# Attention, routed experts and a gated layer in one kernel: the first expert slot is closed at the ninth of twelve tiles

## The chip, the cores and the metric

The kernel runs on one core of a Trainium2 chip. The metric is the device time of one launch in microseconds, as the median of several runs. The profile is one further execution, taken by the hardware profiler.

## What is computed

The reference is cut to what matters here. All arrays are float32.

```python
# attention: 2 batches, 8 heads, 768 positions, head size 64; keys kept: the first n_global=8 and the last n_local=96
scores = scale * q @ k.T + bias(slope of the head, distance); masked; softmax; attn = a @ v
x = attn.transpose(0, 2, 1, 3).reshape(1536, 512)

# routed experts: every row goes to one of E = 8 experts
logits = x @ w_gate                       # 512 -> 8
e_idx = argmax(logits); gate_w = softmax(logits)[e_idx]; eom = sigmoid(x @ w_output_gate)
for e in range(8):
    mask = e_idx == e
    out[mask] = gate_w * eom[e] * (relu(x[mask] @ w1[e]) @ w2[e])     # 512 -> 1024 -> 512

# gated layer on the 1536 rows
return ((out @ w_a) * (out @ w_b)) @ w_out                            # 512 -> 1536 -> 512
```

## The kernel before, in words

The work has three stages, one behind the other on each engine. Five engines run five instruction streams that meet only at semaphores.

**Stage 1, attention and choice of the expert.** The 1536 rows are twelve tiles of 128. An iteration `it` covers two tiles in eight steps `j`, each step a pair of heads: scores on TensorE (line 589), bias and row maximum on VectorE (L1040), exponentials on ScalarE (L800), transposes of the probabilities (L612), values (L639). The rest of a tile lags behind by a set number of steps (`LAG_COPY` to `LAG_RANK`): the attention rows are transposed back (L623), multiplied by the two gates (L627), VectorE finds the expert (`choice`), TensorE counts the rows of each expert so far (`rank_ps`, L601 and L602), and VectorE turns that into a row number of `x_sorted` (L1050, L1086). `x_sorted` lies in HBM and has one region of rows for each expert. GpSimd sends the 128 rows of the tile there with one indirect DMA (`send`, L499). `stage1` writes the first iteration of each batch out and runs the other two in a loop with a register as index. SyncE loads q, k and v of tile t+2 when tile t has freed their buffers (`load_tile`), and fills the slots of `y_sorted` with zeros. The weights of expert 0 come in quarters of 512 KB (`load_quarter`, L459) and are split into a high and a low half in sixteen parts (`first_part`), ScalarE making the high one and VectorE the low one. After the last tile the count goes to VectorE (L650, L1111), which makes the table of slots (L1115 to L1135) and the order in which rows are fetched later (L1140 to L1146).

**Stage 2, experts.** A slot is 128 rows of `x_sorted` that belong to one expert. An expert has as many slots as its rows need. What lies behind the last row of an expert is filled with zeros from `pad_rows` (L326), four regions issued by SyncE and four by ScalarE. For a slot, SyncE loads the rows into `slot_x` (L387 for slot 0, L375 for the others), TensorE transposes them (L662), ScalarE and VectorE split the result into high and low (L834, L1167), TensorE multiplies by w1 (`slot_up`, 24 matmuls of 512 columns: three products, high by high, high by low, low by high, for each of four k and two halves), ScalarE applies relu (L842), TensorE transposes h (L700), the two split it (L852, L1172), and TensorE multiplies by w2 (`slot_down`, 24 matmuls). The order on TensorE is: up of slot s, transposes of x of slot s+1, down of slot s-1, transposes of h of slot s. The weights of the next expert are loaded whole (2 MB, called a piece: piece 2e is w1 of expert e, piece 2e+1 is w2) by GpSimd (L432) into one of two raw buffers, as soon as VectorE has made the low half of the piece before in that buffer, and they are split by ScalarE (L829) and VectorE (L1160) in two parts of 2048 columns. There is one `slot_x`: a load of the next rows waits until ScalarE has kept the two last columns of the ones before (`keep_tags`, semaphore `s_tag`). While the rows of slot 0 are awaited, `keep_warm` runs 40 matmuls that nothing uses.

**Stage 3, the gated layer.** Rows are fetched from `y_sorted` by indirect DMA (L535) in three chunks of 512, multiplied and stored at their home rows. The change leaves it as it is but for one wait of ScalarE ahead of it.

What sets the order around the change is the text of the streams: each engine executes in the order written, and each waits at its semaphores. The lines that matter in SyncE's stream are these, in the order in which they stand:

```python
sp.wait_ge(s_padi, 1)                      # the regions' ends are known
for e in range(E // 2): pad_rows(sp, e)
for par in range(2): sp.wait_ge(s_scat[par], 16 * (T // 2))      # all twelve tiles sent
sp.wait_ge(s_pads[0], 16)
sp.dma_start(slot_x[:], x_sorted[0:P, :]).then_inc(s_sx, 16)     # slot 0
for e in range(1, E): sp.wait_ge(s_pads[e], 16)
sp.wait_ge(s_table, 1)
```

## Time and profile before

| what | value |
|---|---|
| median of 3 runs | 663.74 us (662.46 to 667.11) |
| the profiled execution's own time | 662.79 us |
| span of its trace | 661.0 us |
| mean granted TensorE clock | 0.988 of full |
| TensorE matmul busy | 628.0 us, 95% |
| VectorE busy | 282.5 us, 43% |
| ScalarE busy | 259.7 us, 39% |
| GpSimd busy | 89.1 us, 13% |
| moved by DMA | 81.18 MB, mean 123 GB/s |

The span is the time from the first to the last instruction of the trace; 1.8 us of the execution's time lie around it. The busy time of TensorE holds 114 matmuls of `keep_warm` as well, and matmuls overlap by their pipelining, so that it says little on what could be saved. All times of the trace are microseconds from the start of the span.

### The profile page before, as it was taken

How to read it: one execution, taken by the hardware profiler on the slowest of the kernel's cores; microseconds unless marked ns; L12 is line 12 of the kernel's file. 1: busy time of each engine (PE TensorE's matmuls, PEld its weight loads, DVE VectorE, ACT ScalarE, POOL GpSimd, SP SyncE). 2: the span in 40 equal slices, each digit the busy share in tenths (PEclk: the TensorE clock that was granted, in tenths of full speed). 3: DMA queues.
4: the chain of work that ended last, by engine and by line, in shares of the span. 5: the costliest groups of instructions: out<-in, count | busy, mean ns of one | idle time of the engine just before them, and what ended most of it. 6: DMA issues, size and time to landing. Idle time of an engine off the chain costs nothing.

```text
span 661.0 us, 11258 instructions
## 1 busy us (share of the span) xinstructions
PE 628.0 (95%) x3421; PEld 513.5 (78%) x3422; DVE 282.5 (43%) x667; ACT 259.7 (39%) x489; POOL 89.1 (13%) x183
## 2 busy tenths in 40 slices
PE   8888988878999999999999999999999999999995
PEld 7666666676888888888787888888888888888883
DVE  6587888845445535545535511112111112211110
ACT  2576677606556556556635411114111114111112
POOL 3023423420010000000300500003100002000002
PEclk9999999988999999999999999999999999999998
DMA  7648876468476476476760400002100001000001
GB/s 220 203 139 227 240 208 199 134 224 286 160 233 234 170 241 232 162 252 224 283 225 33 128 0 1 1 0 81 47 0 0 0 0 64 0 0 0 0 0 63
DMA packets 37016, 81.18 MB, mean 123 GB/s; under 512 B 2944, under 2 KB 14336, under 8 KB 36608
## 3 DMA queue, kind: packets, MB, share of 16 engines
q0 software_dynamic: 12704, 52.46, 22.9%
q1 hardware_dynamic: 23712, 27.39, 14.2%
q10 hardware_dynamic: 576, 1.05, 0.5%
q8 instruction: 11, 0.18, 0.1%
q14 instruction: 13, 0.11, 0.0%
HBM read 65.37 MB, written 15.51 MB: 122 GB/s over the span
## 4 chain that ended last, share of the span: by engine, by line
PE 77%; DMA 7%; DVE 6%; issue 5%; ACT 2%; DVEq 1%; POOL 1%; SPq 1%; POOLq 0%; ACTq 0%
PE wide L672 13%; PE wide L674 13%; PE wide L673 13%; PE bank L672 8%; PE bank L674 8%; PE bank L673 8%; PE bank L589 3%; DMA v_own<-v_in 2%; DVE score L1040 2%; PE wide L572 2%; DMA slot_x<-x_sorted 2%; DMA raw<-wout_in 2%; PE wide L639 1%; PE wide L700 1%; PE bank L612 1%
## 5 line engine op out<-in xcount | busy, mean ns | idle before, releaser
L672 PE MATMUL wide<-ffn_xT,wbuf 128*128 128x512 f32 x288 | 112.0, 389 | 0.0
L673 PE MATMUL wide<-ffn_xT,wbuf 128*128 128x512 f32 x288 | 112.0, 389 | 0.0
L674 PE MATMUL wide<-ffn_xT,wbuf 128*128 128x512 f32 x288 | 112.0, 389 | 0.0
L1206 DVE TENSOR_TENSOR prod<-wide,a_sb 128x512 f32<-128x512 f32 x36 | 24.9, 691 | 194.1 <-ACT a_sb L900 194.1
L900 ACT ACTIVATE a_sb<-wide 128x512 f32<-128x512 f32 x36 | 21.5, 597 | 195.3 <-PE wide L674 195.3
L1160 DVE TENSOR_TENSOR wbuf<-raw,wbuf 128x2048 f32 (+1 forms) x36 | 80.9, 2289 | 33.4 <-ACT wbuf L829 33.4
L829 ACT ACTIVATE wbuf<-raw 128x2048 f32 (+1 forms) x36 | 66.9, 1907 | 14.1 <-issue 7.8
L673 PEld LDWEIGHTS wide<-ffn_xT,wbuf 128*128 128x128 f32 x288 | 54.1, 188 | 11.3
L672 PEld LDWEIGHTS wide<-ffn_xT,wbuf 128*128 128x128 f32 x288 | 54.1, 188 | 11.2
L674 PEld LDWEIGHTS wide<-ffn_xT,wbuf 128*128 128x128 f32 x288 | 54.1, 188 | 11.2
L800 ACT ACTIVATE prob<-score,negmax 128x256 f32<-128x256 f32 x96 | 47.8, 500 | 34.9 <-DVE negmax L1040 34.5
L672 PE MATMUL wide<-wbuf,slot_xT 128*128 (+1 forms) x128 | 52.0, 406 | 3.5 <-DVE slot_xT L1167 3.5
L672 PE MATMUL bank<-wbuf,slot_hT 128*128 (+1 forms) x128 | 51.5, 402 | 0.6 <-DVE slot_hT L1172 0.6
L674 PE MATMUL wide<-wbuf,slot_xT 128*128 (+1 forms) x128 | 50.5, 395 | 0.0
L673 PE MATMUL wide<-wbuf,slot_xT 128*128 (+1 forms) x128 | 50.4, 394 | 0.0
L674 PE MATMUL bank<-wbuf,slot_hT 128*128 (+1 forms) x128 | 50.1, 392 | 0.0
L673 PE MATMUL bank<-wbuf,slot_hT 128*128 (+1 forms) x128 | 49.9, 390 | 0.0
L546 POOL DMA_INDIRECT out<-out_sb,home x12 | 11.7, 971 | 262.2 <-ACT out_sb L921 260.4
L589 PE MATMUL bank<-k_sb,q_sb 64*128 64x256 f32 x192 | 34.3, 434 | 12.8 <-DVE negmax L1040 8.0
L1172 DVE TENSOR_TENSOR slot_hT<-wide,slot_hT 128x1024 fp32r<-128x1024 f32 x16 | 19.6, 1225 | 61.3 <-ACT slot_hT L852 61.3
L1040 DVE CUSTOM_DVE_ANT_0 score<-bank,bias 128x256 f32<-128x256 f32 x96 | 37.1, 422 | 18.4 <-PE bank L589 14.5
L672 PE MATMUL bank<-wbuf,prod_s 128*128 128x512 f32 x96 | 37.3, 389 | 0.0
(168 smaller groups left out, 1015.2 us busy)
## 6 DMA issues: line engine op xcount, KB each, us to landing
raw<-w_in POOLq DMA_DIRECT2D x13, 2048.0 KB, 9.9
raw<-w_in POOLq DMA_DIRECT2D x12, 512.0 KB, 5.0
raw<-wab_in POOLq DMA_DIRECT2D x3, 2048.0 KB, 9.2
k_sb<-k_in SPq DMA_DIRECT2D x12, 448.0 KB, 5.7
slot_x<-x_sorted SPq DMA_DIRECT2D x17, 257.0 KB, 2.7
y_sorted<-slot_y SPq DMA_DIRECT2D x16, 257.0 KB, 6.1
q_sb<-q_in SPq DMA_DIRECT2D x12, 256.0 KB, 4.6
v_own<-v_in SPq DMA_DIRECT2D x12, 256.0 KB, 3.0
```

What stands on the lines that cost most here:

```text
L572: nc.tensor.matmul(x_ps[:, 0:P], ones[:], ones[:], start=True, stop=True)
L589: last = nc.tensor.matmul(score_ps[e][:, 0:COLS], q_sb[rows, par, c, :], k_sb[rows, par, :, c, :], start=True, stop=True)
L672: nc.tensor.matmul(out, left[0], right[0], start=first, stop=False)
L673: nc.tensor.matmul(out, left[0], right[1], start=False, stop=False)
L674: return nc.tensor.matmul(out, left[1], right[0], start=False, stop=last)
L800: nc.scalar.activation(prob[:, x, :], score[:, x, :], ACT.Exp, bias=negmax[:, x:x + 1], scale=-1.0, accum_out=rowsum[:, par, 2 * c + e:2 * ...
L829: nc.scalar.activation(dst, src if len(dst.shape) == 2 else src.unsqueeze(1), ACT.Copy).then_inc(s_hi[m], 1)
L900: nc.scalar.activation(a_sb[:], ab_ps[f % 2][0], ACT.Copy).then_inc(s_ac, 1)
L1040: nc.vector.tensor_tensor_reduce(out=score[:, x, :], in0=score_ps[e][:, 0:COLS], in1=bias[:, variant, h, :], scale=-SCALE, scalar=-3.0 * M ...
L1160: last = V.tensor_tensor(low[..., o:o + PART], src if len(hi.shape) == 2 else src.unsqueeze(1), hi, ALU.subtract)
L1172: V.tensor_tensor(slot_hT[:, 1].rearrange("p k n -> p (k n)"), hT_ps[:], slot_hT[:, 0].rearrange("p k n -> p (k n)").bitcast(F32), ALU.sub ...
L1206: V.tensor_tensor(prod[:, f % 2, :], ab_ps[f % 2][1], a_sb[:], ALU.mult).then_inc(s_g, 1)
```

## The change

Slot 0 becomes the first 128 rows of expert 0 as they stand after nine tiles (`CLOSED = 9`). If fewer than 128 have been found by then, the place up to row 128 is left free: VectorE computes that number (`gap`), adds it to expert 0's running count so that later rows land behind row 128, and takes it out of the order at the end. For that case the number of possible slots grows by one (`MAX_SLOTS` 20 instead of 19), and the first 128 rows of `x_sorted` are zeroed at the start. SyncE loads slot 0 when nine tiles are sent. On TensorE the transposes of slot 0 and the first half of its up product stand among the last steps of stage 1, the second half and the transposes of h behind the count, and down of slot 0 ahead of up of slot 1. Slot 1 has a buffer of its own, `slot_x1`. The 40 matmuls of `keep_warm` are gone. Pieces 2 and 3 (expert 1) are both loaded in quarters in stage 1. Four of the `pad_rows` move from ScalarE to GpSimd. `stage1` is written out for all six iterations on TensorE, ScalarE and VectorE. ScalarE waits for the last store of `slot_y` ahead of stage 3, as buffers have new places.

```diff
-MAX_SLOTS = (NTOK - E) // P + E
+MAX_SLOTS = (NTOK + P - 1 - E) // P + E
+CLOSED = 9
...
+        slot_x1 = at("slot_x1", [P, ROW], F32, misc + 28 * KB)
...
+        PARTS_BEFORE = (0, 0, 3, 6, 10, 14, 16)
...
         def stage1(engine, steps, end=2 * BODY):
-            per = QT // 2
-            for b in range(B):
-                steps(b, b * per, range(BODY), True, b == 0, False)
-                with engine.Fori(b * per + 1, (b + 1) * per) as it:
-                    steps(b, it, range(BODY), False, False, False)
+            for it in range(T // 2):
+                steps(it // (T // 4), it, range(BODY), it % (T // 4) == 0, it == 0, False)
             steps(B - 1, T // 2 - 1, range(BODY, end), False, False, True)
...
# SyncE
+            for par in range(2):
+                sp.wait_ge(s_scat[par], 16 * ((CLOSED + 1 - par) // 2))
+            sp.dma_start(slot_x[:], x_sorted[0:P, :]).then_inc(s_sx, 16)
             sp.wait_ge(s_padi, 1)
             for e in range(E // 2):
                 pad_rows(sp, e)
             for par in range(2):
                 sp.wait_ge(s_scat[par], 16 * (T // 2))
-            sp.wait_ge(s_pads[0], 16)
-            sp.dma_start(slot_x[:], x_sorted[0:P, :]).then_inc(s_sx, 16)
-            for e in range(1, E):
+            for e in range(2):
                 sp.wait_ge(s_pads[e], 16)
             sp.wait_ge(s_table, 1)
             n = sp.value_load(table[0:1, 2 * SLOTS:2 * SLOTS + 1], min_val=E, max_val=MAX_SLOTS)
-            for s in (1, 2):
-                sp.wait_ge(s_tag, s)
-                load_slot(s)
+            load_slot(1, slot_x1, s_sx1)
+            for e in range(2, E):
+                sp.wait_ge(s_pads[e], 16)
+            sp.wait_ge(s_tag, 1)
+            load_slot(2, slot_x, s_sx)
...
# GpSimd
+            PACED = {2: ((1, 0),), 3: ((1, 1),), 4: ((1, 2),), 5: ((1, 3),), 6: ((2, 0),), 7: ((2, 1),),
+                     8: ((2, 2), (2, 3)), 9: ((3, 0), (3, 1)), 10: ((3, 2), (3, 3))}
+            for t in range(T):
+                if t:
+                    send(t - 1, (t - 1) % 2)
+                for n, i in PACED.get(t, ()):
+                    if n > 1 and i == 0:
+                        pool.wait_ge(s_first_lo[n - 2], FIRST_PARTS)
+                    load_quarter(n, i)
+                place(t, t % 2)
...
             send(T - 1, 1)
+            pool.wait_ge(s_padi, 1)
+            for e in range(E // 2, E):
+                pad_rows(pool, e)
...
-            pool.wait_ge(s_sx, 16)
-            for n in range(3, 2 * E + 2):
+            pool.wait_ge(s_sx1, 16)
+            for n in range(4, 2 * E + 2):
                 next_piece(n)
...
# TensorE
+            stage1(pe, steps, BODY + 3)
+            pe.wait_ge(s_sx, 16)
+            pe.wait_ge(s_scored, 2 * PAIRS * T)
+            transpose_x(slot_x)
+            steps(B - 1, T // 2 - 1, range(BODY + 3, BODY + 4), False, False, True)
+            pe.wait_ge(s_sxl, 1)
+            pe.wait_ge(s_first_lo[0], FIRST_PARTS)
+            up_half(0, *first_up)
+            steps(B - 1, T // 2 - 1, range(BODY + 4, 2 * BODY), False, False, True)
...
+            up_half(1, *first_up).then_inc(s_mm1, 1)
             pe.wait_ge(s_x, T)
-            with pe.Fori(0, 8):
-                keep_warm(5)
+            pe.wait_ge(s_rankc, T)
+            transpose_h(0)
...
+            down_part(range(6), *first_down)
+            pe.wait_ge(s_sx1, 16)
+            transpose_x(slot_x1)
+            down_part(range(6, KF1), *first_down).then_inc(s_mm2, 1)
             slot_up(1, second)
-            transpose_x(2)
-            slot_down(0, 0)
+            pe.wait_ge(s_sx, 32)
+            transpose_x(slot_x)
             transpose_h(1)
...
# ScalarE
+            stage1(act, steps, BODY + 4)
+            act.wait_ge(s_sx, 16)
+            split_x(0)
+            keep_tags(0, slot_x)
+            steps(B - 1, T // 2 - 1, range(BODY + 4, 2 * BODY), False, False, True)
             act.sem_inc(s_ys, 16)
+            convert(1, 0, wbuf[:, 1, 0, 0, :])
+            relu(0)
+            split_h(0)
             act.wait_ge(s_table, 1)
...
             convert(E + 1, 0, wbuf[:, 1, 0, 0, :])
+            act.wait_ge(s_ys, 16 * n + 16)
...
# VectorE, in the step that counts tile CLOSED - 1
+                        if tt == CLOSED - 1:
+                            V.tensor_scalar(gap[:, 0:1], closed_ps[:, 0:1], -1.0, float(P), ALU.mult, ALU.add).then_inc(s_gap, 1)
...
+                            V.tensor_scalar(gap[:, 0:1], gap[:, 0:1], 0.0, None, ALU.max).then_inc(s_skip, 1)
...
+                            V.tensor_scalar(gap[:, 1:2], gap[:, 0:1], -1.0, float(P), ALU.mult, ALU.add).then_inc(s_skip, 1)
+                            V.tensor_tensor(chosen_sum[0:1, 1 - par, 0:1], chosen_sum[0:1, 1 - par, 0:1].bitcast(F32),
+                                            gap[0:1, 0:1], ALU.add).then_inc(s_skip, 1)
+                            dve.wait_ge(s_skip, 3)
...
# VectorE, behind stage 1
+            split_x(0)                      # among the last steps
...
+            split_h(0)                      # behind the table, ahead of the order
...
+            convert(1, 0, wbuf[:, 1, 0, 0, :], wbuf[:, 1, 0, 1, :], parts=(0,))
             split_x(1)
-            split_h(0)
+            convert(1, 0, wbuf[:, 1, 0, 0, :], wbuf[:, 1, 0, 1, :], parts=(1,))
             convert(1, 1, wbuf[:, 1, 1, 0, :], wbuf[:, 1, 1, 1, :])
```

TensorE at the end of stage 1, before the change. The names behind `waits` are semaphores; `wide` and `bank` are accumulators, `ident` the identity of a transpose, and `ones` the operand of `keep_warm`.

```order
L601 MATMUL wide<-chosen,lower_r 128x8 [waits expert_chosen]
L602 MATMUL wide<-chosen_sum,ones_r 128x8
L623 MATMUL wide<-ident,oT 128x128 [waits x_made,attention_copied]
L623 MATMUL wide<-ident,oT 128x128 x3
L627 MATMUL wide<-wg,oT 128x32 [waits rank_copied]
L627 MATMUL wide<-wg,oT 128x32 x3
L601 MATMUL wide<-chosen,lower_r 128x8 [waits expert_chosen]
L602 MATMUL wide<-chosen_sum,ones_r 128x8
L650 MATMUL bank<-chosen_sum,ones_r 128x8 [waits expert_chosen]
L652 UNCONDITIONAL_BRANCH [waits x_made]
L572 MATMUL wide<-ones 128x128 x5
```

The same place after the change.

```order
L592 MATMUL bank<-ident,slot_x 128x128 [waits scores_biased,slot_x_loaded]
L592 MATMUL bank<-ident,slot_x 128x128 x3
L670 MATMUL wide<-chosen,lower_r 128x8 [waits expert_chosen]
L671 MATMUL wide<-chosen_sum,ones_r 128x8
L695 MATMUL wide<-ident,oT 128x128 [waits x_made,attention_copied]
L695 MATMUL wide<-ident,oT 128x128 x3
L701 MATMUL wide<-wg,oT 128x32 [waits rank_copied]
L701 MATMUL wide<-wg,oT 128x32 x3
L602 MATMUL wide<-wbuf,slot_xT 128x512 [waits first_w1_low,slot_xT_low]
L603 MATMUL wide<-wbuf,slot_xT 128x512
L604 MATMUL wide<-wbuf,slot_xT 128x512
```

The transposes of slot 0 now stand ahead of the count of tile 10, and twelve matmuls of its up product ahead of the count of tile 11.

SyncE at the end of its four `pad_rows`, before the change. `rows_filled_up` are the semaphores of the eight `pad_rows`, `x_scattered` those of the tiles sent.

```order
L326 DMA x_sorted<-zeros 128x514
L387 DMA slot_x<-x_sorted 128x514 [waits rows_filled_up0,x_scattered1,x_scattered0]
L391 TENSOR_LOAD table [waits rows_filled_up5,rows_filled_up6,rows_filled_up4,rows_filled_up7,rows_filled_up3,table_made,rows_filled_up2,rows_filled_up1]
L391 ISA x2
L374 TENSOR_LOAD table [waits slot_tags_kept]
L374 ISA x2
L375 ISA
L375 DMA slot_x<-x_sorted 128x514
```

The same place after the change. `slot_x_56` is `slot_x1`.

```order
L331 DMA x_sorted<-zeros 128x514
L398 TENSOR_LOAD table [waits rows_filled_up1,rows_filled_up0,table_made,x_scattered1,x_scattered0]
L398 ISA x2
L380 TENSOR_LOAD table
L380 ISA x2
L381 ISA
L381 DMA slot_x_56<-x_sorted 128x514
L380 TENSOR_LOAD table [waits rows_filled_up6,rows_filled_up5,rows_filled_up7,rows_filled_up4,slot_tags_kept,rows_filled_up3,rows_filled_up2]
L380 ISA x2
L381 ISA
L381 DMA slot_x<-x_sorted 128x514
```

Behind the pads, the first load was slot 0's and stood ahead of any load of the table; now it is slot 1's, and two loads of the table stand between the wait and its issue.

## Rows read from the trace of the kernel before

**Rows 1.** The page: span, busy time, and the stores of finished slots.

```profile
span 661.0 us, 11258 instructions
PE 628.0 (95%) x3421; PEld 513.5 (78%) x3422; DVE 282.5 (43%) x667; ACT 259.7 (39%) x489; POOL 89.1 (13%) x183
...
y_sorted<-slot_y SPq DMA_DIRECT2D x16, 257.0 KB, 6.1
```

**Rows 2.** Chain that ended last, 128 to 180 us: start, length, what.

```profile
138.27 5.63 DMA x_sorted<-x_cur,posi
143.96 4.34 DMA slot_x<-x_sorted
148.34 0.67 PE bank L662 x4
...
150.53 7.54 DMA slot_x<-x_sorted
...
160.47 0.49 PE wide L672
...
172.99 0.23 PE wide L672
```

**Rows 3.** TensorE in order of time: start, length, line, operation.

```profile
132.32 0.98 PE L627 MATMUL wide<-wg,oT 128*128 128x32 f32 x8
135.61 0.27 PE L601 MATMUL wide<-chosen,lower_r 128*128 128x8 f32 x1 [2.31 <-DVE chosen_sum L1011]
...
150.41 0.79 PE L672 MATMUL wide<-wbuf,slot_xT 128*128 128x512 f32 x1 [1.41 <-DVE slot_xT L1167]
...
165.79 0.39 PE L674 MATMUL wide<-wbuf,slot_xT 128*128 x1
```

**Rows 4.** One window of TensorE alone: busy, granted clock, DMA share, GB/s.

```profile
150.00:151.00 1.00, 0.59 (x1) 0.50 0.73 102
```

**Rows 5.** ScalarE and VectorE in order of time.

```profile
157.56 1.02 ACT L842 ACTIVATE slot_h<-wide 128x1024 f32<-128x1024 f32 x1 [4.23 <-PE wide L674]
158.80 0.60 ACT L834 ACTIVATE slot_xT<-bank 128x512 fp32r<-128x512 f32 x1 [0.22 <-PE bank L662]
...
141.23 0.15 DVE L1135 CAST table<-few 128x1 int32<-128x1 f32 x1
...
159.43 0.69 DVE L1167 TENSOR_TENSOR slot_xT<-bank,slot_xT 128x512 fp32r<-128x512 f32 x1 [3.38 <-ACT slot_xT L834]
160.82 1.23 DVE L1172 TENSOR_TENSOR slot_hT<-wide,slot_hT 128x1024 fp32r<-128x1024 f32 x1 [0.70 <-ACT slot_hT L852]
162.63 4.49 DVE L1160 TENSOR_TENSOR wbuf<-raw,wbuf 128x2048 fp32r<-128x2048 f32 x2 [0.58 <-ACT wbuf L829]
```

**Rows 6.** Issues by SyncE and GpSimd in order of time.

```profile
138.26 4.54 SPq L326 DMA_DIRECT2D x_sorted<-zeros  x4
...
156.35 0.79 POOL L432 DMA_DIRECT2D raw<-w_in  x1 [6.80 <-DVE wbuf L1160]
```

**Rows 7.** DMA, issued 156.0 to 157.2, then 160 to 161: count, KB, us to landing.

```profile
raw<-w_in POOLq DMA_DIRECT2D x1, 2048.0 KB, 8.8
...
slot_x<-x_sorted SPq DMA_DIRECT2D x1, 257.0 KB, 5.3
```

**Rows 8.** DMA queues, 152 to 153, then 155 to 156: packets, MB, share of engines.

```profile
q0 software_dynamic: 87, 0.36, 99.9%
...
q1 hardware_dynamic: 60, 0.12, 33.3%
```

**Rows 9.** Loads of `v_own` in stage 1, all twelve.

```profile
DMA to landing us min/median/max: 2.7/3.0/5.6
```

**Rows 10.** VectorE writes `x_cur`, once a tile, here tiles 4, 5 and 7.

```profile
76.08 0.69 DVE L1076 TENSOR_TENSOR x_cur<-wide,rden 128x512 f32<-128x512 f32 x1
...
85.50 0.69 DVE L1076 TENSOR_TENSOR x_cur<-wide,rden 128x512 f32<-128x512 f32 x1
...
104.94 0.69 DVE L1076 TENSOR_TENSOR x_cur<-wide,rden 128x512 f32<-128x512 f32 x1
```

More of the change, by code:

```diff
@@ L574, in _, with transpose_x, weights, product @@
             keep_warm(WARM_UP)
+            def transpose_x(source):
+                for k in range(KD):
+                    last = nc.tensor.transpose(sxT_ps[:, k * P:(k + 1) * P], source[:, k * P:(k + 1) * P], ident[:])
+                last.then_inc(s_sxT, 1)
+            def weights(e, m):
+                w = wbuf[:, bass.ds(e & 1, 1), m]
+                return w[:, 0, 0, :], w[:, 0, 1, :]
+            def product(out, left, right, first, last):
+                nc.tensor.matmul(out, left[0], right[0], start=first, stop=False)
+                nc.tensor.matmul(out, left[0], right[1], start=False, stop=False)
+                return nc.tensor.matmul(out, left[1], right[0], start=False, stop=last)
@@ new lines, in up_half, with slot_up @@
+            def up_half(n, hi, lo):
+                for k in range(KD):
+                    at_ = slice(k * F1 + n * 512, k * F1 + n * 512 + 512)
+                    last = product(h_ps[:, n * 512:(n + 1) * 512], (slot_xT[:, 0, k, :], slot_xT[:, 1, k, :]),
+                                   (hi[:, at_], lo[:, at_]), k == 0, k == KD - 1)
+                return last
+            def slot_up(s, e):
+                pe.wait_ge(s_sxl, s + 1)
+                pe.wait_ge(s_lo[0], e + 1)
+                hi, lo = weights(e, 0)
+                up_half(0, hi, lo)
+                up_half(1, hi, lo).then_inc(s_mm1, 1)
@@ new lines, in down_part, with slot_down @@
+            def down_part(ks, hi, lo):
+                for k in ks:
+                    at_ = slice(k * DM, (k + 1) * DM)
+                    last = product(y_ps[:], (slot_hT[:, 0, k, :], slot_hT[:, 1, k, :]),
+                                   (hi[:, at_], lo[:, at_]), k == 0, k == KF1 - 1)
+                return last
+            def slot_down(s, e):
+                pe.wait_ge(s_hTl, s + 1)
+                pe.wait_ge(s_lo[1], e + 1)
+                hi, lo = weights(e, 1)
+                down_part(range(KF1), hi, lo).then_inc(s_mm2, 1)
@@ L602, in steps @@
                         nc.tensor.matmul(rank_ps, ones_r[:], chosen_sum[:, par, :], start=False, stop=True).then_inc(s_rank, 1)
+                        if not tail and 2 * it + t == CLOSED - 1:
+                            nc.tensor.matmul(closed_ps, ones_r[:], chosen_sum[:, 1 - par, :], start=True,
+                                             stop=True).then_inc(s_closed, 1)
                     for jw in turned(j):
@@ L625, in steps @@
                             pe.wait_ge(s_rankc, 2 * it + t)
+                        if not tail and 2 * it + t == CLOSED:
+                            pe.wait_ge(s_gap, 1)
                         for c in range(PAIRS):
@@ L656, in _ @@
             second = pe.value_load(table[0:1, 1:2], min_val=0, max_val=E - 1)
-            def transpose_x(s):
-                pe.wait_ge(s_sx, 16 * s + 16)
-                for k in range(KD):
-                    last = nc.tensor.transpose(sxT_ps[:, k * P:(k + 1) * P], slot_x[:, k * P:(k + 1) * P], ident[:])
-                last.then_inc(s_sxT, 1)
-            def weights(e, m):
-                w = wbuf[:, bass.ds(e & 1, 1), m]
-                return w[:, 0, 0, :], w[:, 0, 1, :]
-            def product(out, left, right, first, last):
-                nc.tensor.matmul(out, left[0], right[0], start=first, stop=False)
-                nc.tensor.matmul(out, left[0], right[1], start=False, stop=False)
-                return nc.tensor.matmul(out, left[1], right[0], start=False, stop=last)
@@ L1090, in steps @@
                     for i in range(4):
-                        part = None if tail or j != LOW_AT[i] else first_part(b, it, start, i)
+                        part = None if tail or j != LOW_AT[i] else first_part(it, i)
                         if part is not None:
@@ L1146, in _ @@
+            then(V.tensor_tensor(skipped, skipped, behind_gap, ALU.add))
             V.tensor_tensor(order[:], skipped, c_order[:, :, 0], ALU.add).then_inc(s_order, 1)
[L1149 to L1162 removed]
```

192 lines of the change are left out of this document (84 added, 108 removed).

## The prediction

> **What bounds the kernel now.** I read the page first: TensorE is busy for 628.0 of 661.0 us [rows 1]. That share is an average, and this change touches one place only, the passage from stage 1 to stage 2, so I read on there. The chain of waits over that passage shows no computation at all. It runs through the scatter of the last tile (138.27, 5.63 us), the load of slot 0's rows (4.34 us), four transposes, and the load of slot 1's rows (7.54 us) [rows 2]. TensorE in order of time shows the same from its side: the last useful matmul of stage 1 starts at 135.9, slot 0's first one at 150.41, slot 1's first one at 160.47 [rows 2, 3]. Between them TensorE does 24 matmuls of use, worth 5.6 us. From slot 1 on it hardly stops. So whatever brings the start of slot 2's up product, at 172.99 [rows 2], forward moves the end of the kernel by as much, unless a load comes late later on.
>
> The unit of work: slot 1's up runs from 160.47 to about 166.02, 24 matmuls, 0.231 us each [rows 2, 3].
>
> **The change, part by part.** I follow the time at which slot 2's up starts.
>
> *Tail of stage 1.* The logits of the last tile end at 133.3, and TensorE then idles 2.3 us until its expert is chosen at 135.61 [rows 3]. Slot 0's first twelve matmuls go there: 12 x 0.231 = 2.8 us, from 133.4 to 136.2, so the count comes 0.6 us late. Part of that is hidden, since VectorE waits for GpSimd at that time: I take 0.3. Bounds: 0, and 3.0 if the granted clock were half (5.6 us instead of 2.8). Full clock is the nearer case, because TensorE is given work where it idled before. The window at 150 shows half clock after 3 us with four transposes in them [rows 2, 4].
>
> Slot 0's rows must be there by 131, when their transposes stand in TensorE's stream; everything behind would wait with them. Two tiles of 9.7 us ahead of 138.27 tile 8 is sent, at about 118.8; scatter and load as before (5.63 + 4.34) give 128.8 [rows 2, 10]. There is 2 us to spare; with 7.54 us for the load it costs 1 us.
>
> *Slot 1's rows.* SyncE's four pads stand as before, 4.54 us for four register loads and four issues [rows 6], 1.14 us for a pair. Its wait for the last scatter ended at 143.96. Now two table loads follow before the issue; I take 1.9 us for them (bounds 0.8 and 2.3, two pairs). Issue: 143.96 + 0.3 + 1.9 = 146.2. Landing after 4.34 us (bounds 2.7, the shortest load of as many bytes in rows 9, and 7.54, the load of rows 2 with a piece under way; none is under way here): 150.5. Transposes and split take 2.07 us before the first up matmul of slot 0 (148.34 to 150.41), 2.4 before slot 1's. So slot 1's up starts at 150.5 + 2.2 = 152.7 instead of 160.47.
>
> *What hides slot 0.* The second half of its up ends at 139.3; relu 1.02, transposes of h at most 1.3 (twice the four of 0.67), high half about 1.0 as it has the shape of relu, then VectorE, whose table was ready at 141.4, 1.23 us [rows 2, 5]: down starts at 143.8. Its first 18 matmuls take 4.2 us, to 148.0, or 8.3 us at half clock, to 152.1. Half clock for the first three microseconds, as at 150 [rows 4], gives 149.6. This ends before slot 1's rows land, so slot 0 costs nothing. If the clock stayed low throughout, it would cost 1.6. The last six matmuls cover part of slot 1's split. The 40 matmuls of `keep_warm` had no user; their going frees nothing but this cover.
>
> *Slot 1 to slot 2.* Up of slot 1: 152.7 + 5.55 = 158.2. Down of slot 0 no longer stands behind it, so relu and the split of slot 2's rows come on the path: relu 1.02, ahead of the split on ScalarE, then 1.67 us as from 158.80 to 160.47 [rows 2, 5]. Slot 2's up starts at 158.2 + 0.1 + 1.0 + 1.7 = 161.0. Before it was 172.99: 12.0 us earlier. VectorE's conversions for expert 1 do not bind: piece 2's high half is made before slot 1 and piece 3's beside it; the low halves, two times 4.49 us [rows 5] with slot 1's split between, end at 159.3.
>
> *What is late next.* Piece 4 is issued when piece 2's low half is ready: 152.5 + 2.25 = 154.8, only 1.6 us earlier than now (156.35 [rows 6]), and piece 5 at about 159.4. Slot 3's rows can be asked for when slot 2's are split, at 161.0. They are needed when slot 2's up ends, 5.55 us later, where before a down product stood between as well. A slot load that is issued with a piece under way took 7.54 us, another 5.3 [rows 2, 7]; TensorE waits 0 to 2.0 us. I take 1.9, as two pieces are under way. The weights do not bind: piece 4 lands at 163.7 (8.8 us [rows 7]) and is used by slot 4, some 20 us later.
>
> The trace says how such a load is held up. Loaded at 150.53, slot 1's rows move nothing from 152 to 153, where GpSimd's queue has 99.9% of the engines; from 155 to 156 SyncE's queue has 33.3% [rows 8]. So the load waits some 3.5 us and then gets its turns while the piece is still under way. The Trainium skill ("DMA: Bandwidth & Descriptors", Queues, rings and completion order) says the DMA engines take turns between queues, a whole packet at a time. By that rule a second piece queued behind the first adds nothing, and the time is the one forecast here; without it the first rival holds.
>
> *Stage 1.* Loops written out: a written-out tile took 9.42 us (76.08 to 85.50), looped ones 9.72 (85.50 to 104.94, two tiles) [rows 10]; eight tiles were looped, so the gain is 0 to 2.4, of which I take 1.2, since part of the difference is weight parts that stay. The gap: four small VectorE operations, the nearest row says 0.15 each [rows 5], each with a wait between, and one matmul of eight columns: 0 to 1.5, I take 0.8. More quarters: three are loaded more in the second batch of tiles, two pairs at once. `v_own` is what a tile waits for in stage 1, 3.0 us in the median and 5.6 at most [rows 9]: 0 to 2.6 us in each of four tiles, I take 0.8 in all. Sum +0.4, bounds -2.4 and +6.
>
> *At nothing:* the wait for the last `slot_y` store ahead of stage 3 (such stores took 6.1 us in the median [rows 1]) stands where ScalarE first converts a piece (some 4 us) and TensorE a first pair of products, 5.5 us. If that cover were gone it would cost 2 us. GpSimd's four pads: with 0.79 us an issue [rows 6] plus 1.1 for a register load they end 8 us behind the last send, at 147, and only slot 2's load needs them. The unused slot passes as one more skipped turn of a loop.
>
> Sum: 662.79 - 12.0 + 1.9 + 0.4 = 653.1, on the profiled execution, which lies 0.95 below the median of 663.74. I forecast 653.0.
>
> **The rivals.**
>
> *First: slot 3's rows queue behind both pieces.* For it: the loads of 7.54 us ended about when their piece did. Against: the turns from 155 to 156 [rows 8]. Pieces 4 and 5 are then through at 154.9 + 2 x 8.8 = 172.5 [rows 7], TensorE waits from 166.6, 6 us instead of 1.9: 657.2.
>
> *Second: slot 2's rows are asked for after piece 4.* SyncE needs all eight pads, four of them now GpSimd's. If the last lands after 155, slot 2's rows come at 163, where TensorE wants them at 158.2: +4.8, 658. Against: 147 plus the 5.6 us of the longest small load [rows 9] is 152.6. The Trainium skill (same page, Latency and other measured facts) gives GpSimd's DMAs a first byte about 0.4 us later than SyncE's; taken in by itself it moves 152.6 to 153.0 and decides nothing.
>
> *Third, the slow side: loads of tiles 8 to 11 wait behind the quarters.* Pieces 2 and 3 come in stage 1, two pairs of quarters at once. A pair is half a piece, 4.4 us [rows 7]. If each of four tiles waited that long, +17.6: 670.7. It decides from 2.4 us a tile, which is `v_own` landing after 5.4 instead of 3.0; the longest seen is 5.6 [rows 9]. Against: only two tiles have a pair ahead of them, and the fixed quarters of the first batch left `v_own` at such times.
>
> *Fourth: the change does not do what it says.* If expert 0 had under 128 rows after nine tiles, a gap opens and may cost a slot, 12.5 us (160.47 to 172.99): 665.6. Sixteen slots were stored before [rows 1]. Counting the reference's argmax on its own inputs, expert 0 has 171 rows after nine tiles and 219 at the end: no gap, still sixteen. It would decide from 90 rows or fewer.
>
> **How the numbers follow.** The forecast has 0.68, with a range of its own from 648 to 656.5 (slot 1's landing -1.6 to +3.2, stage 1 -2.4 to +3, low clock +1.6, slot 3 -1.9 to 0). First rival 0.12, second 0.08, third 0.04, fourth 0.02. The remaining 0.06 is stage 1 at its upper bound or slot 0's rows late: 656 to 660. The range is 647 to 659. About 1% is what a measurement of this kernel tells from no change: 657.1 and below is faster. The forecast lies there, with a half of the first rival and a third of the second and of the rest: 0.79. Slower is the third: 0.04. The same: 0.17.
>
> **What would show it.** Right: TensorE's first up matmul among the last steps of stage 1 at full clock; slot 1's load issued at 146 and landed at 150.5; slot 2's up at 161; a wait of up to 2 us for `slot_x` behind it; sixteen stores. Wrong: a wait of 5 us or more for `slot_x` around 160 to 170 (first or second rival, told apart by which slot); `v_own` above 5 us in tiles 8 to 11; a granted clock of half throughout slot 0's down; seventeen stores. The forecast as a whole is wrong if slot 2's up starts 12 us earlier but the end does not follow.

## The result, and the profile after

The changed kernel takes 658.22 us in the median of 17 runs (652.55 to 663.66), the kernel before on the same chip 663.45 us (659.3 to 667.27, 17 runs). The ratio is 0.9908, with a 95% interval from 0.9886 to 0.993: 5 to 6 us less, about half of the 10.7 us forecast. The interval lies wholly under 1, so there is a gain, but one smaller than the 1% from which the prediction would call it faster. Single runs of the changed kernel spread over 11 us, twice the gain, and the longest has the lowest mean granted clock (0.980, against 0.993 in the shortest). The profiled execution took 657.53 us. Its page, as [rows 1] of before:

```profile
span 655.9 us, 10721 instructions
...
PE 621.7 (95%) x3342; PEld 505.5 (77%) x3343; DVE 282.9 (43%) x674; ACT 258.9 (39%) x489; POOL 94.9 (14%) x190
...
y_sorted<-slot_y SPq DMA_DIRECT2D x16, 257.0 KB, 6.4
```

Sixteen stores: the slots are as many as before. The span is 5.1 us shorter. To see where this comes from, cut both traces at two marks: the logits of the last tile (the start of the eight matmuls from `oT` and `wg`) and the transposes of slot 3's rows. The second mark of before, in TensorE's order of time:

```profile
178.30 0.60 PE L662 MATMUL bank<-ident,slot_x 128*128 128x128 f32 x4
```

TensorE of the changed kernel in order of time (start, length, line, operation; in brackets the idle time ahead and what ended it), as [rows 3]:

```profile
136.30 0.98 PE L701 MATMUL wide<-wg,oT 128*128 128x32 f32 x8
137.55 0.50 PE L602 MATMUL wide<-wbuf,slot_xT 128*128 128x512 f32 x1 [0.27 <-DVE slot_xT L1165]
140.54 0.25 PE L734 MATMUL bank<-chosen_sum,ones_r 128*128 128x8 f32 x1
...
148.31 0.50 PE L602 MATMUL bank<-wbuf,slot_hT 128*128 128x512 f32 x1 [2.37 <-DVE slot_hT L1170]
...
154.14 0.60 PE L592 MATMUL bank<-ident,slot_x 128*128 128x128 f32 x4
156.45 0.50 PE L602 MATMUL wide<-wbuf,slot_xT 128*128 x1 [0.33 <-DVE slot_xT L1165]
...
162.00 0.60 PE L592 MATMUL bank<-ident,slot_x 128*128 128x128 f32 x4
163.28 1.09 PE L636 MATMUL wide<-ident,slot_h 128*128 128x128 f32 x8 [0.68 <-ACT slot_h L871]
165.55 0.50 PE L602 MATMUL wide<-wbuf,slot_xT 128*128 x1 [1.18 <-issue]
...
172.75 0.60 PE L592 MATMUL bank<-ident,slot_x 128*128 128x128 f32 x4
```

| | before | after | difference |
|---|---|---|---|
| to the last tile's logits | 132.32 | 136.30 | +4.0 |
| from there to slot 3's transposes | 178.30 - 132.32 = 45.98 | 172.75 - 136.30 = 36.45 | -9.5 |
| from there to the end | 661.0 - 178.30 = 482.7 | 655.9 - 172.75 = 483.2 | +0.4 |

The passage gives what it was to give. Stage 1 takes 4.0 us of it back. The reader finds where by one row a tile: VectorE's writes of `x_cur`, as [rows 10], here tiles 2 to 5 of the changed kernel.

```profile
53.00 0.69 DVE L1123 TENSOR_TENSOR x_cur<-wide,rden 128x512 f32<-128x512 f32 x1
...
66.32 0.69 DVE L1123 TENSOR_TENSOR x_cur<-wide,rden 128x512 f32<-128x512 f32 x1
...
75.30 0.69 DVE L1123 TENSOR_TENSOR x_cur<-wide,rden 128x512 f32<-128x512 f32 x1
...
87.25 0.69 DVE L1123 TENSOR_TENSOR x_cur<-wide,rden 128x512 f32<-128x512 f32 x1
```

A tile that nothing disturbs takes 9.0 us (66.32 to 75.30), less than the written-out 9.42 of [rows 10]. Up to tile 2 the changed kernel is ahead (53.00 against 57.53). Then three tiles take 13.3, 11.95 and, from 115.78 to 128.27, 12.5 us; they are called tiles 3, 5 and 9 here, by the row of `x_cur` that ends them. In each of the three TensorE waits for a load of `v_own`, and then works at a lower clock for a while. TensorE at the three places:

```profile
59.04 0.70 PE L658 MATMUL bank<-k_sb,q_sb 64*128 64x256 f32 x4 [2.85 <-DMA v_own<-v_in]
...
79.98 0.70 PE L658 MATMUL bank<-k_sb,q_sb 64*128 64x256 f32 x4 [1.49 <-DMA v_own<-v_in]
...
121.01 0.70 PE L658 MATMUL bank<-k_sb,q_sb 64*128 64x256 f32 x4 [1.90 <-DMA v_own<-v_in]
```

The sums of such waits in stage 1, from 17 to 137 us (in total, times, longest):

```profile
PE bank L658 <- DMA v_own<-v_in: 8.6, 7, 2.9
```

The same list and stretch of before:

```profile
PE bank L589 <- DMA v_own<-v_in: 3.8, 5, 1.4
```

And the granted clock in windows that contain the three places (busy, clock, DMA share, GB/s), with a shorter one behind the first wait:

```profile
61.00:62.00 1.00, 1.00 (x6) 0.50 0.95 369
60.00:70.00 10.00, 9.53 (x77) 0.83 0.52 167
80.00:90.00 10.00, 9.53 (x76) 0.83 0.59 180
120.00:130.00 10.00, 8.52 (x68) 0.83 0.60 195
```

Before had 1.00 in these three stretches of 10 us. It has one such fall of its own in stage 1, behind a wait of 1.38 us for `v_own`:

```profile
30.00:40.00 10.00, 9.29 (x76) 0.83 0.44 128
```

Look also at what waits: L658 is the product of k and q, which uses no `v_own` at all. It waits because one semaphore counts the loads of k, q and v together. The chain that ended last has the three loads (start, length):

```profile
53.17 5.83 DMA v_own<-v_in
...
75.75 4.19 DMA v_own<-v_in
...
115.98 4.99 DMA v_own<-v_in
```

All twelve, as [rows 9]; the median was 3.0 before:

```profile
DMA to landing us min/median/max: 2.9/3.5/6.6
```

Issues by SyncE and GpSimd in the passage, as [rows 6]: the four pads of SyncE, the load of slot 1 (first of three), the last pad of GpSimd, piece 4.

```profile
142.46 4.03 SPq L331 DMA_DIRECT2D x_sorted<-zeros  x4
...
149.80 15.19 SPq L381 DMA_DIRECT2D slot_x<-x_sorted  x3
...
147.88 0.54 POOL L331 DMA_DIRECT2D x_sorted<-zeros  x1 [0.90 <-issue]
...
158.91 0.76 POOL L441 DMA_DIRECT2D raw<-w_in  x1 [10.48 <-DVE wbuf L1157]
```

Counted from the logits, slot 1's load is issued at +13.5 (the forecast: 146.2 - 132.3 = 13.9) and piece 4 at +22.6 (forecast +22.5).

### The profile page after: what moved, and what is told of

Read it like the earlier page. It is cut to its first block, busy times and chain, and to the rows that moved or that the text cites. A ratio compares the mean times of both kernels' runs of the same rounds, so it can differ in the third digit from the quotient of the medians.

```text
span 655.9 us, 10721 instructions
## 1 busy us (share of the span) xinstructions
PE 621.7 (95%) x3342; PEld 505.5 (77%) x3343; DVE 282.9 (43%) x674; ACT 258.9 (39%) x489; POOL 94.9 (14%) x190
## 3 DMA queue, kind: packets, MB, share of 16 engines
q1 hardware_dynamic: 24000, 27.91, 14.6%
## 4 chain that ended last, share of the span: by engine, by line
PE 81%; DMA 6%; DVE 5%; issue 3%; ACT 2%; POOL 1%; SPq 1%; ACTq 0%; POOLq 0%; DVEq 0%
PE wide L602 14%; PE wide L604 14%; PE wide L603 14%; PE bank L602 9%; PE bank L604 9%; PE bank L603 9%; DMA v_own<-v_in 5%; PE bank L658 4%; PE wide L713 2%; PE wide L586 2%; DVE score L1075 2%; PE wide L636 1%; DMA raw<-wab_in 1%; PE bank L684 1%; DVE wbuf L1157 1%
## 5 line engine op out<-in xcount | busy, mean ns | idle before, releaser
L602 PE MATMUL bank<-wbuf,slot_hT 128*128 (+1 forms) x128 | 52.3, 409 | 2.8 <-DVE slot_hT L1170 2.8
L604 PE MATMUL bank<-wbuf,slot_hT 128*128 (+1 forms) x128 | 50.7, 396 | 0.0
L603 PE MATMUL bank<-wbuf,slot_hT 128*128 (+1 forms) x128 | 50.5, 394 | 0.0
L658 PE MATMUL bank<-k_sb,q_sb 64*128 64x256 f32 x192 | 35.3, 446 | 14.2 <-DMA v_own<-v_in 8.6
```

Source lines behind the costliest of these rows:

```text
L602: nc.tensor.matmul(out, left[0], right[0], start=first, stop=False)
L603: nc.tensor.matmul(out, left[0], right[1], start=False, stop=False)
L604: return nc.tensor.matmul(out, left[1], right[0], start=False, stop=last)
L658: last = nc.tensor.matmul(score_ps[e][:, 0:COLS], q_sb[rows, par, c, :], k_sb[rows, par, :, c, :], start=True, stop=True)
```

## The experiments

Each kernel was timed in five rounds beside the kernel before. The chips differ a little (its medians there: 665.33 for experiments 1 to 4, 665.3 for 5 to 8, 663.21 for 9 to 12), so only ratios to it are compared; 0.001 is 0.66 us. "The passage" is the stretch between the two marks above.

**1. `no_quarters`.** Is it the added quarters that cost stage 1 its time?

```diff
 def load_quarter(n, i):
+    if n >= 2:
+        pool.dma_start(raw[:, n % 2, o:o + 16].unsqueeze(1), src[:, i * k:i * k + 1, 0:16]).then_inc(...)
+        return
```

> The changed kernel with the eight quarters of pieces 2 and 3 cut to 16 columns each, so that stage 1 carries nearly none of their 4 MB; it leaves out the weights of expert 1, the choice of experts and all instructions stay. Theory A (the added quarters make v_own land late, TensorE waits at a tile's start, and its granted clock falls behind the wait; stage 1 ended 4.0 us later than before because of it): the tiles from 6 on lose nothing any more, the last logits come at 130 to 133 instead of 136.3, time 652 to 655, ratio to the kernel before 0.982 to 0.988. Theory B (the written-out loops or the gap's operations cost the 4 us): time as the changed kernel, 658, ratio 0.991. Piece 4 cannot come earlier by it, so stage 2 is the same under both.

Four of these eight quarters (piece 2) stand in stage 1 of the kernel before as well, at later tiles; the change adds the four of piece 3.

Measured: 0.985 (0.9814 to 0.9887), 655.73 us, 3.9 us better than the change by the ratios, with intervals that just touch. The waits for `v_own` fell from 8.6 to 3.3 us, and the logits of the last tile start at 134.26. The first of these quarters is issued at 92.21 in the changed kernel, so only what comes behind can be their work: from tile 6's `x_cur` to the last logits it is 39.70 us there (96.60 to 136.30) and 35.65 here (98.61 to 134.26), 4.05 less. So the quarters have a part in it. One long tile of 14.6 us stays, and has another cause (experiment 7).

**2. `loops_written_out`.** The kernel before with stage 1 written out for all six iterations.

```diff
-for b in range(B): steps(...) once, then engine.Fori(...)
+for it in range(T // 2): steps(it // (T // 4), it, range(BODY), it % (T // 4) == 0, it == 0, False)
```

> The kernel before with stage 1 written out for all six iterations on TensorE, ScalarE and VectorE and nothing else. Theory A: written-out tiles are faster, 9.0 to 9.4 us against 9.7, eight tiles, so 1 to 4 us faster than before, ratio 0.994 to 0.998. Theory B (the code written out is what costs): 2 to 4 us slower, ratio 1.003 to 1.006.

Measured: 0.9974 (0.9946 to 1.0001). The gain is 1.7 us as it stands, near the 1.2 of the prediction, and cannot be told from none. The traces show more: tile 10's `x_cur` is written at 127.14, against 131.03 before. Experiment 12 gives the cleaner comparison.

**3. `one_buffer`.** Slot 1 goes into `slot_x`, loaded when slot 0 is split.

```diff
-load_slot(1, slot_x1, s_sx1)      # then pads 2 to 7, tag 1
+sp.wait_ge(s_tag, 1)
+load_slot(1, slot_x, s_sx1)       # then pads 2 to 7, tag 2
```

> The changed kernel with slot 1 loaded into slot_x like every other slot, behind the tags of slot 0, and slot 2 behind the tags of slot 1. Theory A (slot 0's tags are kept some 14 us before slot 1 is asked for, and slot 2 is needed 6 us after slot 1's tags): within 0.5 us of the changed kernel, slot 2's load issued at about 156 and landed at 159, before 162. Theory B (the second buffer carries part of the gain): slot 2's rows then come behind piece 4 and TensorE waits 3 to 5 us for them, 661 to 663, ratio 0.997 to 1.0.

Measured: 0.9918 (0.9884 to 0.9952), the same as the change. The span of its trace is 663.9 us, 8 more than the change's, so no times are compared across the two, and only the order of its waits is read. Slot 2's transposes stand without a wait in brackets, although their load was asked for later:

```profile
160.44 0.49 PE L603 MATMUL wide<-wbuf,slot_xT 128*128 x1 [0.33 <-DVE slot_xT L1166]
166.02 0.60 PE L593 MATMUL bank<-ident,slot_x 128*128 128x128 f32 x4
```

Slot 1's up takes 5.6 us, the load 2.7. The second buffer is worth nothing that shows here.

**4. `no_gap`.** The computation of `gap`, and the waits around it, are taken out; `gap` is set to zero.

```diff
-if tt == CLOSED - 1: dve.wait_ge(s_closed, 1)
...
-V.tensor_scalar(gap[:, 0:1], closed_ps[:, 0:1], -1.0, float(P), ALU.mult, ALU.add).then_inc(s_gap, 1)
...
-if not tail and 2 * it + t == CLOSED: pe.wait_ge(s_gap, 1)
+then(nc.vector.memset(gap[:], 0.0))
```

> The changed kernel without the four operations, the matmul and the waits that make the gap; the gap is set to zero at the start, which this data has, so it leaves out the case of fewer than 128 rows. Theory A: the gap costs 0.5 to 1 us at tile 8 and nothing more: 657 to 657.7, ratio 0.990. Theory B (it is what made stage 1 late by 4 us): 654, ratio 0.985.

Measured: 0.9929 (0.9897 to 0.9961). The gap costs nothing that can be measured. With intervals of 0.2 to 0.3% on either side, the 0.8 us of the prediction (0.0012) is too small to be confirmed or ruled out; the 4 us of theory B are ruled out. Its profile shows the wait that the prediction looked for, the one for slot 3's rows, whose load took 8.3 us:

```profile
172.27 0.66 PE L592 MATMUL bank<-ident,slot_x 128*128 128x128 f32 x4 [1.72 <-DMA slot_x<-x_sorted]
```

**5. `filled`.** Matmuls without a use keep TensorE busy where it waits in the passage.

```diff
+fill(8)
 transpose_h(0)
+fill(12)
...
+fill(8)          # ahead of down of slot 0
...
 transpose_x(slot_x)
+fill(5)
 transpose_h(1)
+fill(9)
```

> The changed kernel with unused 128-column matmuls (identity by identity, into a free bank) in four gaps of TensorE: 8 ahead of and 20 behind the transposes of h of slot 0, 5 ahead of and 9 behind those of slot 1. Theory A (down of slot 0 and up of slot 2 ran at half clock for 4 us each because TensorE had idled ahead of them): both start at full clock, slot 1's rows are transposed at their landing and not 1.4 us later, up of slot 2 loses no 2 us: 3 us off, 655, ratio 0.985 to 0.988. Theory B (the rows of slot 1 and the splits set the time, the clock is made up for by waits): 0 to 1 us, ratio 0.990.

Measured: 0.9946 (0.9917 to 0.9975), no better than the change. The clock did what it was to do. A window over the rest of the passage:

```profile
150.00:178.00 28.00, 27.48 (x152) 1.00 0.64 211
```

Yet the passage is 37.20 us long instead of 36.45. The fillers stood in the way themselves: VectorE had split slot 2's rows at 165.99, and TensorE was at its fillers until it began slot 2's up at 168.35. From slot 2's transposes (163.55) to its up are 4.80 us, where the changed kernel has 3.55 (162.00 to 165.55):

```profile
165.11 1.04 PE L640 MATMUL wide<-ident,slot_h 128*128 128x128 f32 x8
165.98 2.17 PE L592 MATMUL bank<-ident 128*128 128x128 f32 x18
168.35 0.49 PE L606 MATMUL wide<-wbuf,slot_xT 128*128 x1 [0.20 <-issue]
...
165.30 0.69 DVE L1174 TENSOR_TENSOR slot_xT<-bank,slot_xT 128x512 fp32r<-128x512 f32 x1 [1.10 <-ACT slot_xT L873]
```

**6. `down_split`.** Four of the eight parts of slot 0's down run ahead of slot 1's transposes, two behind them, and two behind up of slot 1.

```diff
-down_part(range(6), *first_down)
+down_part(range(4), *first_down)
...
 transpose_x(slot_x1)
-down_part(range(6, KF1), *first_down).then_inc(s_mm2, 1)
+down_part(range(4, 6), *first_down)
 slot_up(1, second)
 transpose_x(slot_x)
+down_part(range(6, KF1), *first_down).then_inc(s_mm2, 1)
```

> The changed kernel with the last two k of slot 0's down moved behind up of slot 1 and the transposes of slot 2, where TensorE waits for relu. Theory A: TensorE has 1.4 us less to do ahead of slot 1's rows, which it was late for in the changed kernel, and idles less ahead of slot 2's up, which then starts at full clock: 1.4 to 3.3 us off, ratio 0.986 to 0.989. Theory B (the chain relu, split of x on ScalarE and VectorE sets slot 2's start, and the clock falls all the same): 0 to 1.4 us, ratio 0.989 to 0.991.

Measured: 0.9937 (0.9906 to 0.9968), no gain. Its passage is 35.92 us. TensorE now comes to slot 1's transposes before their rows do and waits 1.30 us, then 0.77 for slot 3's. What was saved on one side is waited for on the other.

**7. `values_apart`.** The change, with semaphores of their own for the loads of v. TensorE waits for them at the first product that uses v.

```diff
-sp.dma_start(v_own[:, par, :], ...).then_inc(s, 16)
+sp.dma_start(v_own[:, par, :], ...).then_inc(s_v[par], 16)       # v_win alike
-pe.wait_ge(s_qk[par], 64 * it + 64 + 32 * (b + 1))
+pe.wait_ge(s_qk[par], 32 * it + 32 + 16 * (b + 1))
...
+if c == 0: pe.wait_ge(s_v[par], 32 * of + 32 + 16 * (in_b + 1))   # ahead of probT x v
```

> The changed kernel with a semaphore of its own for the loads of v: TensorE waits for them only ahead of the first product with v of a tile, four steps in, and starts the scores when q and k are there. Theory A (the wait for v_own at a tile's start and the clock's fall behind it are what stage 1 lost): the waits on v_own go, 8.6 us in the changed kernel's profile, and the three tiles of 12 to 13 us come down to 9: 8 to 14 us off, 645 to 650, ratio 0.970 to 0.979. Theory B (VectorE and ScalarE bind a tile, v_own is hidden anyway): 0 to 3 us off.

Measured: 0.9789 (0.9757 to 0.9821), 649.72 us against 665.3. That is 8 us better than the change, and the fastest kernel that computes the whole reference. No wait for `v_own` is left in its list of stage 1, and the last logits start 8.6 us earlier:

```profile
127.67 0.98 PE L702 MATMUL wide<-wg,oT 128*128 128x32 f32 x8
```

The tiles up to the tenth take 8.9 to 9.3 us, but for one. Tile 6 takes 12.7 (79.56 to 92.24). The reader finds why on ScalarE, which waits for the last quarter of piece 1, 5.5 us on its way, with TensorE behind it:

```profile
80.93 0.63 ACT L853 ACTIVATE wbuf<-raw 128x512 fp32r<-128x512 f32 x1 [2.60 <-DMA raw<-w_in]
...
83.60 0.66 PE L696 MATMUL wide<-ident,oT 128*128 128x128 f32 x4 [2.26 <-ACT oT L823]
```

The quarter is issued with tile 5 in both kernels. Before, the first part of its piece is converted with tiles 8 and 9; the change does it with tiles 6 and 7 (`PARTS_BEFORE`, `act.wait_ge(s_raw[m], 64)`). This wait is no accident of one run: the profiles of all nine experiments on the changed kernel (1, 3 to 7 and 9 to 11) have it, 1.9 to 3.6 us long, and their tile 6 takes 10.5 to 15.1 us. Experiment 1 has 3.02 us in its 14.6 us tile, experiment 6 this one, in a tile of 14.7:

```profile
87.50 0.63 ACT L850 ACTIVATE wbuf<-raw 128x512 fp32r<-128x512 f32 x1 [3.56 <-DMA raw<-w_in]
```

Only the profile of the change itself has no such wait, and 9.35 us for tile 6; tile 5, just ahead, had lost 2.9 us there to `v_own`. One more thing differs by the edit: GpSimd's first load of weights waited for the same count, now waits for q and k alone, and is issued at 7.26 us instead of 9.02.

**8. `values_apart_before`.** The same semaphores in the kernel before.

> The kernel before with the same semaphore of its own for the loads of v. Theory A: its profile shows 3.8 us of waits on v_own and one stretch at half clock behind one of them, so it gains less than the changed kernel: 4 to 8 us off, ratio 0.988 to 0.994. Theory B: no change.

Measured: 0.9905 (0.9882 to 0.9927), 6.3 us better than before: as much as the whole change brings, for an edit of a few lines.

**9. `va_no_quarters`.** Experiments 1 and 7 together.

> The changed kernel with a semaphore of its own for v, and with the eight quarters of pieces 2 and 3 cut to 16 columns (it leaves out expert 1's weights). Theory A (the quarters cost stage 1 its time only by way of v_own at a tile's start): within 1 us of values_apart, ratio 0.977 to 0.980. Theory B (they cost by another way too, q and k or the scatters): 3 us or more off it, ratio 0.974 or less.

Measured: 0.9755 (0.9723 to 0.9786), 2.3 us under experiment 7. The intervals overlap, and it lies between the two theories: not settled. It still has the wait for the last quarter of piece 1 (2.28 us), since that quarter is not among those taken out.

**10. `va_down_split`.** Experiments 6 and 7 together.

> values_apart with the last two k of slot 0's down behind up of slot 1. Theory A: 1.4 to 3 us off values_apart, ratio 0.974 to 0.977. Theory B (slot 1's rows and the relu chain set the time, and down_split alone showed no gain): within 1 us, ratio 0.977 to 0.980.

Measured: 0.9818 (0.9783 to 0.9853). No gain here either.

**11. `va_half_behind`.** Experiment 7, with the first half of slot 0's up taken from among the last steps of stage 1 and put behind the count.

```diff
-up_half(0, *first_up)             # among the last steps
...
+up_half(0, *first_up)             # behind the count
 up_half(1, *first_up).then_inc(s_mm1, 1)
```

> values_apart with the first twelve up matmuls of slot 0 taken out of the last steps of stage 1 and put behind the count, ahead of the other twelve. Theory A (TensorE was late for slot 1's rows by 1.4 us, so what goes in front of them lengthens the path, while the count comes 0.6 us earlier): 1.5 to 3 us more than values_apart, ratio 0.981 to 0.984. Theory B (slot 1's rows set the time and slot 0 is hidden either way): the same or 0.6 less, ratio 0.977 to 0.979.

Measured: 0.9894 (0.9854 to 0.9934), 7 us worse than experiment 7 by the ratios, 5.0 by the spans (652.4 against 647.4). Theory A expected 1.5 to 3, theory B nothing. TensorE then waits as before while the last tile is chosen, and the passage is 42.26 us instead of 37.08:

```profile
127.11 0.98 PE L702 MATMUL wide<-wg,oT 128*128 128x32 f32 x8
130.51 0.35 PE L671 MATMUL wide<-chosen,lower_r 128*128 128x8 f32 x1 [2.43 <-DVE chosen_sum L1050]
...
143.75 0.79 PE L603 MATMUL bank<-wbuf,slot_hT 128*128 128x512 f32 x1 [2.37 <-DVE slot_hT L1174]
150.66 0.60 PE L593 MATMUL bank<-ident,slot_x 128*128 128x128 f32 x4
...
169.37 0.66 PE L593 MATMUL bank<-ident,slot_x 128*128 128x128 f32 x4 [1.45 <-DMA slot_x<-x_sorted]
```

Counted from the logits, down of slot 0 starts at +16.6 instead of +12.0, and slot 1's transposes at +23.5 instead of +17.9. Twelve matmuls worth 2.8 us, put where TensorE idled, thus save some 5 us. The trace shows where the rest comes from: behind the idle time the granted clock is at half, which in experiment 7 it is not (1.00 from 128 to 137):

```profile
130.00:135.00 5.00, 4.49 (x12) 0.50 0.29 108
```

The 24 up matmuls take 7.8 us from 131.15, where at full clock they take 5.6, so this is 2.2 us. Down runs at half clock for longer too: from its start to slot 1's transposes are 6.9 us, in experiment 7 5.8.

**12. `va_before_written_out`.** Experiments 2 and 8 together: everything but the handover itself.

> The kernel before with the semaphore of its own for v and with stage 1 written out. Theory A (a written-out tile is 0.2 to 0.5 us faster, and with v apart no clock falls blur it): 1.5 to 4 us off values_apart_before, ratio 0.985 to 0.988; what is left to values_apart, 0.979, is the passage to stage 2. Theory B (writing out gains nothing once v is apart): as values_apart_before, 0.9905.

Measured: 0.987 (0.9839 to 0.9901), 655.45 us, 2.3 us under experiment 8. No wait for `v_own` blurs either trace: the looped tiles of experiment 8 take 9.3 to 9.6 us, written out they take 8.9 to 9.1, and from tile 0 to tile 10 that is 87.97 us instead of 90.94, 3.0 less. This is what experiment 7 is to be compared with, and it gives the change of the passage its own worth: 0.9789 / 0.987 = 0.992, some 5 us. The passage of the profiles is 9.5 to 10.5 us shorter; the rest is lost in stage 1. The last logits stand here at 123.40:

```profile
123.40 0.98 PE L625 MATMUL wide<-wg,oT 128*128 128x32 f32 x8
```

Against 127.67 in experiment 7 that is 4.3 us, and tile 6 takes 8.8 us here (79.41 to 88.19) and 12.7 there, 3.9 of them. So what stage 1 still loses once v is apart is ScalarE's wait for the fourth quarter: the change's new timetable asks for it too early. That a later conversion or an earlier load of this quarter would bring the 4 us back was not tried.

## Why the prediction came out as it did

**What bounds the kernel, and the passage: right.** From the last logits to slot 3's transposes 36.45 us were measured. The forecast had slot 3's transposes at 161.0 + 5.55 + 1.9 = 168.5, 36.2 us behind 132.3. The end follows: the rest of the kernel is 483.2 us against 482.7.

**Two of its steps were off and cancelled.** Slot 1's rows landed 3.2 us after their issue, not 4.34, at +16.7 from the logits where the forecast had +18.2. But slot 0's down, which the prediction called hidden, was not: slot 1's transposes had to wait for its first 18 matmuls until 154.14, +17.8, 1.1 us behind the landing. The prediction had these matmuls end at +17.3, with three microseconds of half clock in them. That half clock came, from about 149.0 to 152.4. The window of TensorE in its middle:

```profile
150.00:152.00 2.00, 2.00 (x6) 0.50 0.69 171
```

**The wait of 1.9 us for slot 3's rows: in this profile right in size, wrong in kind.** TensorE did not wait. Slot 2's up came at half clock behind the idle time of its split, 7.2 us long (165.55 to 172.75) where slot 1's took 5.55, and this hid the load. The window is from its middle:

```profile
166.00:168.00 2.00, 2.00 (x7) 0.51 1.05 309
```

The load itself took 7.5 us, with pieces 4 and 5 both under way (issued at 158.91 and 162.99):

```profile
slot_x<-x_sorted SPq DMA_DIRECT2D x1, 257.0 KB, 7.5
```

In experiment 4, where it took 8.3, the wait of the forecast stands in the trace, and so it does in experiments 1, 3, 6, 7 and 9 to 11, 0.4 to 1.9 us long. So the forecast had the wait as most profiles show it. The first rival wanted 12 us for the load and did not come. SyncE's queue moves nothing from 165 to 168 and has 34.3% of the engines from 169 to 170. By the rule that the prediction had weighed, of the Trainium skill ("DMA: Bandwidth & Descriptors", Queues, rings and completion order), the engines take turns between queues. The trace agrees: the load took 7.5 us here and 8.0 to 8.9 in experiments 4, 7, 9 and 11 with two pieces under way, against 7.54 before with one, and not 12.

**The insertion among the last steps: right, and worth more than the prediction knew.** The first up matmul stands at 137.55, 1.25 us behind the logits, at full clock. Put behind the count it costs 5 us (experiment 11), more than 2 of them by the lower clock. Slot 0's rows were there in time: their transposes at 134.72 wait for no load.

**Stage 1: the term that failed.** The prediction put it at +0.4 (bounds -2.4 and +6); it was +4.0. Its own parts add up to a wider upper bound: 1.5 for the gap and four times 2.6 for `v_own` are 11.9, not 6.

Writing out was sized too small, if anything: 1.2 forecast, 1.7 in experiment 2, 2.3 by the ratios and 3.0 by the tiles in experiment 12. The 9.42 us that the prediction took for a written-out tile held a wait of 0.23 us for `v_own`; undisturbed ones take 8.9 to 9.1. What the gap costs is too small to be measured (forecast 0.8).

The failed term is "0.8 in all" for more quarters and `v_own`. The prediction counted three more quarters and two pairs; the change loads four more (its page has sixteen of 512 KB, before twelve), in three pairs. The waits grew by 4.8 us (3.8 to 8.6), and by the tiles' rows three tiles together took 10.8 us more than three undisturbed ones of 9.0. Three things were missing in it.

First, the idle time itself: loads of 5.83 and 4.99 us, where 3.0 was the median of before. The third rival had this mechanism and asked for it at the loads of tiles 8 to 11; of the three long waits only the last is at one of these (the load at 115.98 is tile 11's), and +4.0 is a quarter of that rival's size.

Second, what follows each idle time: TensorE soon goes on at half clock, so a wait of 1.49 us (tile 5) costs 2.9 us and one of 2.85 costs 4.3. The prediction reckoned with half clock in slot 0's down and never in stage 1. The Trainium skill describes this ("TensorE: Matmul & The Clock Gate", HAM oscillation — how this bites in real kernels): groups of matmuls parted by waits for a DMA start cold, at the low clock. The trace agrees but for the start: behind the wait that ends at 59.04 the granted clock is 1.00 to 60, 0.61 from 60 to 61, 0.50 from 61 to 63, and 1.00 again from 64.

Third, the weights of expert 0: ScalarE converts the first part of piece 1 two tiles earlier than before, and waits for its last quarter (experiment 7). The prediction has no term for this. The profile of the change does not show it, but all nine profiles of the experiments on it do.

How much of this is the added quarters is settled in part. Tile 6's `x_cur` is written at 96.60, against 95.33 before, +1.3, and from there to the last logits are 39.70 us against 36.99, +2.7. The waits of tiles 3 and 5 come before 92.21, where the first quarter of piece 2 is issued, so they are not the work of the quarters that were added or moved forward. Experiment 1 puts some 4 us on what comes behind, and experiments 7 and 8 show that both kernels lose time at the wait for `v_own` (8 and 6 us). Why the loads of tiles 3 and 5 were long is open; the profiles of the experiments mostly have other long tiles.

**Range and chances.** 658.2 lies within 647 to 659, near its end, and beyond the forecast's own 656.5. It is in the part (stage 1 near its upper bound, 656 to 660) to which the text gave 0.06, so the range held by little, and the forecast with its 0.68 missed. The gain is 0.9% where over 1% was held likeliest. The other rivals stayed out: slot 2's rows came in 2.6 us without a wait, and there are sixteen slots.

## What to carry to other kernels

When loads of several operands count on one semaphore, the first user of any of them waits for all. Look at which operand the waiting instruction really reads: giving v a semaphore of its own was worth 6 to 8 us here, more than the rebuilt handover. When work is brought forward, ask of each load that moves with it who stands behind it in the queues, and take a stall of TensorE at more than its length, since the matmuls behind it run at the lower clock. Work with a use in an idle place pays; fillers there did not. And look at more than one profile before a loss is put down to one cause: that of the changed kernel lacks a wait that nine near copies of it have.

## What the runs showed of the hardware

- Behind waits of TensorE of 1.4 to 2.9 us for a load the granted clock fell to half for a while; those of tiles 3 and 5 each cost about 1.4 us more than their own length.
- Fillers that held the clock at 1.00 through the passage (150 to 178 us) did not shorten it: 37.20 against 36.45 us.
- A slot's load of 257 KB took 2.6 and 3.2 us with no piece of weights issued ahead of it, and 7.5 to 8.9 us with two pieces under way (7.5 in the changed kernel, 8.3 in experiment 4, 8.9 in experiment 9).
- Twelve useful matmuls moved out of an idle time of TensorE cost more than their own 2.8 us: the 24 of the product then ran in part at half clock, 7.8 us instead of 5.6 (experiment 11).
